# Attention and two MLPs: softplus from ScalarE's table in one pass, and every engine's loops written out

**Profiler page.** How to read it: one execution, slowest core, us unless ns; L and a number is a source line. 1 busy time by engine, 2 the same in 40 slices (tenths; PEclk the granted TensorE clock), 3 DMA queues, 4 the chain that set the end, 5 groups by cost and what they waited for, 6 DMA issues and landing times.

```text
span 750.8 us, 14968 instructions
## 1 busy us (share of the span) xinstructions
PE 703.0 (94%) x5068; PEld 681.3 (91%) x5068; DVE 478.1 (64%) x665; ACT 410.6 (55%) x681; POOL 412.3 (55%) x404
## 2 busy tenths in 40 slices
PE   6989999998779999999989999999888799999998
PEld 6889899987779999999979899989778799999997
DVE  2989999679981165551069999894999412755401
ACT  2977788566753253333149787874767324433420
POOL 5787774067674434444587776622777544444441
PEclk9999999999999999999999999999999899999999
DMA  8326321021223313323826516020212222222221
GB/s 217 93 67 158 94 63 56 1 57 57 65 62 85 98 57 98 84 84 86 228 71 154 122 36 157 0 56 16 70 56 71 74 82 78 75 84 84 85 71 64
DMA packets 28484, 62.18 MB, mean 83 GB/s; under 512 B 3744, under 2 KB 3872, under 8 KB 28448
## 3 DMA queue, kind: packets, MB, share of 16 engines
q1 hardware_dynamic: 27008, 59.26, 28.8%
q10 hardware_dynamic: 1440, 2.43, 0.9%
HBM read 59.31 MB, written 2.36 MB: 82 GB/s over the span
## 4 chain that ended last, share of the span: by engine, by line
PE 47%; PEld 20%; DVE 16%; issue 8%; POOL 4%; ACT 2%; DMA 1%; SPq 0%; DVEq 0%; PEldq 0%; POOLq 0%; ACTq 0%
PE ps L744 8%; PE ps L806 8%; PE ps L803 8%; PE ps L804 8%; PEld ps L803 7%; PEld ps L806 7%; PE ps L731 7%; DVE prob L634 7%; PEld ps L804 6%; PE ps L721 5%; PE ps L722 4%; DVE prob L527 2%; DVE prob L627 2%; DVE prob L625 2%; DMA k_raw<-in_kT 1%
## 5 line engine op out<-in xcount | busy, mean ns | idle before, releaser
L324 POOL TENSOR_TENSOR w_lo<-w_raw,w_hi 128x512 fp32r<-128x512 f32 x136 | 192.5, 1416 | 227.3 <-ACT w_hi L360 218.4
L803 PE MATMUL ps<-xt_hi,w_hi 128*128 128x288 f32 x640 | 180.3, 297 | 16.6 <-DVEq L632 16.6
L804 PE MATMUL ps<-xt_lo,w_hi 128*128 128x288 f32 x640 | 178.4, 294 | 0.0
L803 PEld LDWEIGHTS ps<-xt_hi,w_hi 128*128 128x128 f32 x640 | 120.2, 188 | 20.9 <-issue 20.7
L803 PE MATMUL ps<-big_hi,w_hi 128*128 128x288 f32 x448 | 127.7, 299 | 10.9 <-DVE big_lo L620 6.8
L806 PE MATMUL ps<-xt_hi,w_lo 128*128 128x288 f32 x640 | 136.8, 295 | 0.0
L804 PE MATMUL ps<-big_lo,w_hi 128*128 128x288 f32 x448 | 126.9, 299 | 0.0
L360 ACT CAST w_hi<-w_raw 128x512 fp32r<-128x512 f32 x136 | 83.3, 614 | 75.2 <-PE ps L806 73.7
L804 PEld LDWEIGHTS ps<-xt_lo,w_hi 128*128 128x128 f32 x640 | 120.3, 188 | 0.1
L527 DVE TENSOR_SCALAR_CACHE_REDUCE prob<-ps 128x1152 f32<-128x1152 f32 x72 | 97.6, 1355 | 35.6 <-PE ps L722 32.8
L371 ACT ACTIVATE prob<-prob,neg_max 128x1152 f32<-128x1152 f32 x72 | 91.0, 1263 | 32.4 <-DVE prob L527 32.4
(11 more groups left out here) (69 smaller groups left out, 1092.2 us busy)
## 6 DMA issues: line engine op xcount, KB each, us to landing
w_raw<-in_w_stream SPq DMA_DIRECT2D x136, 256.0 KB, 2.6
k_raw<-in_kT SPq DMA_DIRECT2D x32, 288.0 KB, 4.6
q_raw<-in_qT SPq DMA_DIRECT2D x32, 288.0 KB, 5.9
v_raw<-in_v SPq DMA_DIRECT2D x16, 288.0 KB, 7.6
out_x<-prob ACTq DMA_DIRECT2D x8, 288.0 KB, 2.3
ident<-in_eye ACTq DMA_DIRECT2D x1, 64.0 KB, 1.8
gain<-in_rms_g ACTq DMA_DIRECT2D x1, 2.0 KB, 1.8
```

Source lines behind the costliest of these rows:

```text
L324: g.tensor_tensor(w_lo[:, s, :], w_raw[:, s, :], w_hi[:, s, :].bitcast(F32), ALU.subtract).then_inc(pool_self.sem, 1)
L803: mm(dst[:, half], wh, x_h[:, half], start=start, stop=False)
L804: mm(dst[:, half], wh, x_l[:, half], start=False, stop=False)
```

**Old kernel.**

- median of three runs: 752.67 us
- profiled execution, its own time / span: 752.63 us / 750.8 us
- TensorE busy (matmul): 703.0 us, 94%
- VectorE busy: 478.1 us, 64%
- ScalarE busy: 410.6 us, 55%
- GpSimd busy: 412.3 us, 55%
- mean granted TensorE clock: 0.988

**Reference program.**

```python
def _attn_ref(q, k, v):
    q_pool = q.reshape(B, H, S // 2, 2, D).mean(axis=3)
    scores = 1.0 / np.sqrt(D) * np.matmul(q_pool, k.transpose(0, 1, 3, 2))
    scores = scores - np.max(scores, axis=-1, keepdims=True)
    attn = np.exp(scores)
    attn = attn / (np.sum(attn, axis=-1, keepdims=True) + 1e-09)
    return np.matmul(attn, v)

def _moe_ref(x, w_in, w_out):            # w_in 512 x 2048, w_out 2048 x 512
    h = x @ w_in
    g = np.maximum(h, 0.0) + np.log1p(np.exp(-np.abs(h)))      # softplus
    return g @ w_out

def _moe2_ref(x, w_gate, w_val, w_out, rms_g):    # 512 x 1536, 1536 x 512
    xn = x / np.sqrt(np.mean(x * x, axis=-1, keepdims=True) + 1e-06) * rms_g
    g = xn @ w_gate
    silu = g * (1.0 / (1.0 + np.exp(-g)))
    return silu * (xn @ w_val) @ w_out
```

**Patch.** The loops that ran on the engines' own loop instructions become Python loops, so that the whole program is written out; the counters no longer have to be set back at a loop's turn, and indices are constants. In the up projection, softplus is one ScalarE activation from the accumulators to `log_b[s]`; its Abs, Exp and Ln, VectorE's three passes of correction and sum, and GpSimd's subtraction go. The accumulator is free once that activation is done (`g_raw` takes the place of `h_free`). ScalarE copies the high part after the cast of the same step's weights, and VectorE subtracts the low part. A load of the softplus table set stands at the end of attention in each batch.

```diff
-    def rebase(self, eng):
-        if self.seen:
-            eng.sem_inc(self.sem, -self.seen)
-        self.seen = 0
-
-
-def looper(eng, channels):
-
-
-    @contextmanager
-    def loop(start, end, awaited=None):
-
-        awaited = channels if awaited is None else awaited
-        for c in awaited:
-            c.rebase(eng)
-        others = [c for c in channels if c not in awaited]
-        before = [c.seen for c in others]
-        with eng.Fori(start, end) as i:
-            yield i
-            for c in awaited:
-                c.rebase(eng)
-            assert before == [c.seen for c in others]
-
-    return loop
+    def also(self):
+
+        return Signal(self.sem)
...
+        g_done, log_free = g_raw.also(), g_full.also()
...
-            with loop(0, B):
-                with loop(0, H // 2, heads):
+            for _ in range(B):
+                for _ in range(H // 2):
                     split_pair()
-                for s in range(WR):
-                    weight_lo(s)
-
-                with loop(0, N1 // WR, [f_ready, whi_ok, pool_self]):
-                    for s in range(WR):
-                        weight_lo(s)
-                        pool.wait_ge(f_ready.sem, f_ready.more())
-                        g.tensor_tensor(frac_b[s % 2], exp_b[s % 2], frac_b[s % 2],
-                                        ALU.subtract).then_inc(r_ready.sem, 1)
-                with loop(0, (NW - N1) // WR - 1, [whi_ok, pool_self]):
-                    for s in range(WR):
-                        weight_lo(s)
+                for n in range(NW):
+                    weight_lo(n % WR)
...
+                a.preload_act_table_set("softplus")
...
-                def g_high(n, s):
-                    act.wait_ge(g_raw.sem, g_raw.more())
+                def up1(n, s):
+                    act.wait_ge(h_full.sem, h_full.more())
+                    if n >= WR:
+                        act.wait_ge(log_free.sem, log_free.more())
+                    a.activation(halves(log_b[s]), pair(s), ACT.Softplus).then_inc(g_raw.sem, 1)
+                    weight_hi(s)
+                    act.wait_ge(g_done.sem, g_done.more())
                     a.copy(block(big_hi, n), log_b[s]).then_inc(g_hi.sem, 1)
 
-                def up1(n, s, first=False):
-                    act.wait_ge(h_full.sem, h_full.more())
-                    a.activation(halves(exp_b[s % 2]), pair(s), ACT.Abs).then_inc(act_self.sem, 1)
-                    weight_hi(s)
-                    act.wait_ge(act_self.sem, act_self.more())
-                    a.activation(exp_b[s % 2], exp_b[s % 2], ACT.Exp, scale=-1.0).then_inc(act_self.sem, 1)
-                    act.wait_ge(act_self.sem, act_self.more())
-                    act.sem_inc(e_ready.sem, 1)
-                    a.activation(log_b[s], exp_b[s % 2], ACT.Ln, bias=1.0).then_inc(l_ready.sem, 1)
-                    if not first:
-                        g_high(n - 1, (s - 1) % WR)
-
-                for s in range(WR):
-                    up1(s, s, first=(s == 0))
-                with loop(1, N1 // WR, [h_full, g_raw, act_self, *wraw_in]) as i:
-                    for s in range(WR):
-                        up1(i * WR + s, s)
-
-
-                def gain_of(f):
-                    return gain[:, f:f + 1] if isinstance(f, int) else gain[:, bass.ds(f, 1)]
+                for n in range(N1):
+                    up1(n, n % WR)
+                act.wait_ge(log_free.sem, log_free.more(WR))
...
                 def g_low(n, s):
                     dve.wait_ge(g_hi.sem, g_hi.more())
                     d.tensor_tensor(block(big_lo, n), log_b[s], block(big_hi, n).bitcast(F32),
                                     ALU.subtract).then_inc(g_full.sem, 1)
 
-                def up1(n, s, first=False):
-                    dve.wait_ge(e_ready.sem, e_ready.more())
-                    d.tensor_scalar(frac_b[s % 2], exp_b[s % 2], 1.0, -1.0, ALU.add, ALU.add).then_inc(f_ready.sem, 1)
-                    dve.wait_ge(l_ready.sem, l_ready.more())
-                    d.scalar_tensor_tensor(halves(log_b[s]), pair(s), 0.0, halves(log_b[s]),
-                                           ALU.max, ALU.add).then_inc(dve_self.sem, 1)
-                    if not first:
-                        g_low(n - 1, (s - 1) % WR)
-                    dve.wait_ge(dve_self.sem, dve_self.more())
-                    dve.sem_inc(h_free.sem, 1)
-                    dve.wait_ge(r_ready.sem, r_ready.more())
-                    d.tensor_tensor(log_b[s], log_b[s], frac_b[s % 2], ALU.add).then_inc(g_raw.sem, 1)
-
-                for s in range(WR):
-                    up1(s, s, first=(s == 0))
-                with loop(1, N1 // WR, [e_ready, l_ready, g_hi, r_ready, dve_self]) as i:
-                    for s in range(WR):
-                        up1(i * WR + s, s)
-                g_low(N1 - 1, WR - 1)
-
+                for n in range(N1):
+                    g_low(n, n % WR)
...
-                pe.wait_ge(w_ready.sem, w_ready.more())
-                up(WR - 1, pair(WR - 1), h_full)
-                with loop(1, N1 // WR, [w_ready, h_free]):
-                    for s in range(WR):
-                        pe.wait_ge(w_ready.sem, w_ready.more())
-                        pe.wait_ge(h_free.sem, h_free.more())
-                        up(s, pair(s), h_full)
-
+                for n in range(WR - 1, N1):
+                    pe.wait_ge(w_ready.sem, w_ready.more())
+                    if n >= WR:
+                        pe.wait_ge(g_raw.sem, g_raw.more())
+                    up(n % WR, pair(n % WR), h_full)
 
                 def down1(f, first=False):
-                    pe.wait_ge(h_free.sem, h_free.more())
+                    pe.wait_ge(g_raw.sem, g_raw.more())
                     for s in range(WR):
                         pe.wait_ge(w_ready.sem, w_ready.more())
```

More of the change, by code:

```diff
@@ L1 @@
-from contextlib import ExitStack, contextmanager
+from contextlib import ExitStack
 import concourse.bass as bass
@@ L140, in pair @@
         def pair(s):
[L142 to L145, removed]
+            flat = ps[:, 2 * BANK * s:2 * BANK * (s + 1)]
             return flat.rearrange("p (a c) -> p a c", a=2)[:, :, 0:HALF]
@@ L154, in block @@
         def block(tensor, n):
-            if isinstance(n, int):
-                return tensor[:, n * Q:(n + 1) * Q]
-            return tensor[:, bass.ds(n * Q, Q)]
+            return tensor[:, n * Q:(n + 1) * Q]
         def xblock(tensor, f):
-            if isinstance(f, int):
-                return tensor[:, f, :]
-            return tensor[:, bass.ds(f, 1), :].rearrange("p a q -> p (a q)")
+            return tensor[:, f, :]
         def pt(tensor, par):
@@ L185, in scratch @@
             return prob[:, i * Q:(i + 1) * Q]
-        exp_b, frac_b, log_b = [scratch(0), scratch(1)], [scratch(2), scratch(3)], [scratch(4 + i) for i in range(WR)]
+        log_b = [scratch(4 + i) for i in range(WR)]
         gate_b, val_b = [scratch(0), scratch(1)], [scratch(2), scratch(3)]
@@ L207, in attention_mlp_program @@
         w_ready, w_free = ch("w_ready"), ch("w_free")
-        h_full, h_free = ch("h_full"), ch("h_free")
-        e_ready, l_ready = ch("e_ready"), ch("l_ready")
-        f_ready, r_ready = ch("f_ready"), ch("r_ready")
+        h_full = ch("h_full")
         g_raw, g_hi, g_full = ch("g_raw"), ch("g_hi"), ch("g_full")
+        g_done, log_free = g_raw.also(), g_full.also()
         y_full, y_free = ch("y_full"), ch("y_free")
@@ L228, in _ @@
         def _(sp):
-            loop = looper(sp, [raw_free, wraw_free])
             def load_head(b, h, par):
@@ L234, in load_head @@
                 for half in (slice(0, D), slice(D, P)):
-                    sp.dma_start(k_raw[half, par, :], kT[bass.ds(g * D, D), :]).then_inc(k_in[par].sem, 16)
+                    sp.dma_start(k_raw[half, par, :], kT[g * D:(g + 1) * D, :]).then_inc(k_in[par].sem, 16)
                 for half in (slice(0, D), slice(D, P)):
                     sp.dma_start(q_raw[half, par, :, :].rearrange("p a q -> p (a q)"),
-                                 qT[bass.ds(g * D, D), :]).then_inc(q_in[par].sem, 16)
+                                 qT[g * D:(g + 1) * D, :]).then_inc(q_in[par].sem, 16)
                 sp.dma_start(v_raw[:, par, :, :].rearrange("p j d -> p (j d)"),
-                             v[bass.ds(g * P, P), :]).then_inc(v_in[par].sem, 16)
+                             v[g * P:(g + 1) * P, :]).then_inc(v_in[par].sem, 16)
             def load_weight(n, s):
                 sp.wait_ge(wraw_free.sem, wraw_free.more())
-                rows = w_stream[n * P:(n + 1) * P, :] if isinstance(n, int) else w_stream[bass.ds(n * P, P), :]
-                sp.dma_start(w_raw[:, s, :], rows).then_inc(wraw_in[s].sem, 16)
+                sp.dma_start(w_raw[:, s, :], w_stream[n * P:(n + 1) * P, :]).then_inc(wraw_in[s].sem, 16)
             sp.sem_inc(raw_free.sem, 2)
             sp.sem_inc(wraw_free.sem, WR)
-            with loop(0, B) as b:
```

(71 more changed lines are left out.)

**After the run.** Change in run time: -5.1%.

The kernel after takes 713.52 us (711.49 to 715.09), the kernel before, run beside it, 752.08 us (750.87 to 753.16): a ratio of 0.9486, with a 95% interval of 0.9456 to 0.9516. That is 38.6 us saved. The prediction was 690 us, 682 to 700.

The account below looks back on a forecast made before the run. TensorE was taken to bound the kernel except in the first MLP's up projection, where VectorE held it back. The terms were 752.7 - 58.2 - 3 + 2 - 2 = 691; the forecast was 690 us, between 682 and 700.

Parts of the forecast that it names:

- The main cause: First MLP's up projection: VectorE busy throughout with four passes per softplus block, TensorE working 12.48 of 15.00 us.
- the pace after: Up projection, first batch: TensorE runs through 324 matmuls at 0.131 us, 42.5 us; other engines stay below 3.15 us a block.
- the time before that was set against it: First batch, 152.04 to 223.65: 71.6 us against 42.5 of matmuls, so 29.1 us saved, 58.2 in two batches.
- the clock: Granted clock fell after TensorE's pauses, to 0.95 and 0.81; without pauses some 3 us more back.
- the table loads: Ahead of the last attention steps: two new loads of 1.28 us each on ScalarE, counted as 2 us lost.
- the loops: Written-out loops outside the up projection change little; perhaps 2 us saved at attention's loop turns.
- The other side: Up projection: softplus and copies share no table set, two loads (2.6 us) per block, about 765 us; chance of slower 0.03.

Follow-up runs that it names:

- run 15: Not a run label: the words "had run 15 of the 16 products" say TensorE ran 90 matmuls of its first down block in the kernel before.

**Why the prediction was right in its cause and wrong in its size.**

**The main cause, as measured.** In the up projection of the first MLP, VectorE's four passes per block of softplus set the pace, 4.2 us a block where TensorE needs 3.15, and TensorE waited for it. With only the correction passes of VectorE and GpSimd left out, and everything else as before, the kernel took 716.9 us instead of 752.7, and TensorE worked for the whole of 165 to 180 us instead of for 12.48 us of the 15. With the one pass of the change in the looped kernel, an Abs standing in for the table's softplus, it took 717.3 instead of 753.4. The change itself gives 713.5 instead of 752.1.

**Right: the pace after.** The prediction counted 324 matmuls at 0.131 us from the first read of the accumulators to the down projection, 42.5 us. The trace after has 42.5 us in either batch (152.86 to 195.32 and 501.90 to 544.36), TensorE busy throughout, since ScalarE's three passes of a block (softplus 0.652 us, casts 0.614 and 0.678) sum to 1.94 us against TensorE's 3.15.

**Wrong: the time before that was set against it.** "From the first accumulator read at 152.04 to the first down-projection weight load at 223.65 is 71.6 us", said the prediction, and it counted 324 matmuls of TensorE in that stretch. But 223.65 was not the first load; it was the end of TensorE's last wait. The first down matmul had started at 206.21: TensorE waits for one block of softplus at a time, so that it had run 15 of the 16 products of its first down block, 90 matmuls, while VectorE was still behind. With them the stretch holds 414 matmuls, 54.2 us at 0.131 each, and 71.6 - 54.2 leaves 17.4 us to be had a batch, not 29.1. Measured were 17.8 us in batch one (11.7 up to the first down matmul, 6.1 in the first down block, which no longer waits for the last blocks of softplus) and 18.2 in batch two, 36.0 against 58.2 us forecast for both. That difference of 22 us is the miss. (The prediction's own sum, 752.7 - 58.2 - 3 + 2 - 2, is 691.5, and it then said 690.)

Two runs show that the work done ahead made it. With TensorE held until all 16 blocks were ready the kernel before took 774.7 us and the kernel after 723.0, 51.7 us apart instead of 38.6. In that pair the stretch that the prediction meant is 70.4 and 45.9 us in either batch, 24.5 apart. Of the 4.6 us that then still lack to 29.1, the kernel after spends 3.4 on its own last block, which the wait brings into the open (a pause of 3.25 us), and 1.2 are the sooner end of the stretch in the kernel before.

The trace before had a number to hold against the forecast. TensorE's waits for VectorE there were 18.0 and 6.8 us, 24.8 in all, while the sum asked for 58.2 us from them. All idle time of TensorE in the two stretches of both batches was 26.9 us (8.8 and 4.5 in batch one, 9.1 and 4.5 in batch two). The rest of the 36.0 is that matmuls between pauses take longer: the same 324 were busy for 45.34 us before and 42.40 after, at a granted clock of 1.00 both times; a part is the slower clock behind the last waits.

**Right in kind, too small: the clock.** The prediction expected some 3 us back from a clock that no longer falls after pauses. After the last waits for softplus the granted clock was 0.50 (the third number from the right, behind the stretch and the busy time of each engine):

```profile
224.10:227.40 3.30, 3.30 (x16) 3.30 (x15) 1.44 (x3) 1.90 (x3) 2.00 (x3) 0.50 0.29 79
589.40:596.00 6.60, 5.81 (x24) 5.81 (x25) 2.33 (x4) 2.89 (x5) 3.99 (x3) 0.50 0.36 117
```

In the kernel after it is 1.00 in the whole down projection. At 0.50 half of these 9.9 us is lost, so that about 5 us came back, an estimate from these rows. 2.8 us are seen in the rest of the down projection, with the same matmuls and no wait in either kernel (48.20 to 47.44 us in batch one, 49.47 to 47.45 in batch two); the others lie inside the 6.1 and 6.4 us of the first down blocks.

**Nearly right: the table loads.** Forecast at 2 us for both. The load of 1.28 us stands in line between two of ScalarE's passes that feed TensorE, and the last attention steps went from 18.17 to 19.46 and from 18.17 to 19.47 us: 2.6 us. Every profiled kernel with the load has 19.5 us there and every one without it 18.2. The Trainium skill, "ScalarE: Activation LUTs", section "What ACT_TABLE_LOAD costs", has about 1,283 ns for the load, and the trace agrees (1,283). By its further 1,380 ns of drain the two would have cost an estimated 5.3 us; the trace has the next copy start 0.01 us after the load, and the stage grew by the load alone.

**About right, perhaps too small: the loops.** Forecast at 2 us, at attention's loop turns. With nothing but the loops written out the kernel took 748.6 us instead of 753.4, 4.8 us less (interval of the ratio 0.9915 to 0.9954). With softplus in one pass 36.0 us were saved with the loops kept and 38.6 with them written out, 2.6 us more, with intervals that overlap. Most of it lies where batch two begins: 110.0 us become 106.3 from the first gate block to the first scores. A pause of 2.03 us before attention's first matmul is gone, and the matmuls behind it no longer run at half the clock, 1.0 us; the last 0.7 of those 3.7 us were not traced. Attention's own scores in batch two took 117.1 us before and 120.6 after. The kernel after with only the wait for all 16 blocks added took 118.7 there, so some 1.9 of these 3.5 us belong to the one execution that was profiled and not to the change. The other looped kernels took 117.8 to 118.1, so at most 1.6 us can be a cost of the written-out program, and whether they are stays open.

**The other side was not met.** The strongest way to a slower kernel was two table loads for every block. The trace after has one softplus load per batch, and ScalarE goes from softplus to the copies of the weights and back with none between.

**What to carry to other kernels.**

Before a stretch is compared with the sum of its matmuls, count every matmul that ran in it: find the first start of the next stage's matmuls and not the end of the last wait (here 17.4 us earlier), and hold the saving against the idle time that the engine's waits show. Consumers that wait for one block at a time hide a slow producer, and what they hide is not there to be won. When several engines share a chain, drop the passes of one of them in an experiment: here leaving out three passes of correction on VectorE and GpSimd brought 35.8 us, with ScalarE's five passes per block left as they were.

**What the runs showed that was not expected.**

VectorE's subtraction of one shape had two durations, and which one it had went with GpSimd. In the kernel before, `big_lo` took about 1.5 us, and the last addition of softplus 1.84, each beside a subtraction of GpSimd's; two lines of VectorE and two of GpSimd, from their timelines:

```profile
172.08 1.46 DVE L620 TENSOR_TENSOR big_lo<-prob,big_hi 128x576 f32 x1
173.46 1.84 DVE L634 TENSOR_TENSOR prob<-prob 128x576 f32<-128x576 f32 x1
...
171.51 1.41 POOL L343 TENSOR_TENSOR prob<-prob 128x576 f32<-128x576 f32 x1 [1.07 <-DVE prob L625]
173.02 1.67 POOL L324 TENSOR_TENSOR w_lo<-w_raw,w_hi 128x512 fp32r<-128x512 f32 x1
```

With the correction left out the same `big_lo` starts when GpSimd is not at work, and takes 0.76 us:

```profile
171.93 0.76 DVE L616 TENSOR_TENSOR big_lo<-prob,big_hi 128x576 f32 x1
...
169.97 1.29 POOL L324 TENSOR_TENSOR w_lo<-w_raw,w_hi 128x512 fp32r<-128x512 f32 x1 [1.61 <-ACT w_hi L357]
172.89 1.29 POOL L324 TENSOR_TENSOR w_lo<-w_raw,w_hi 128x512 fp32r<-128x512 f32 x1 [1.63 <-ACT w_hi L357]
```

By the Trainium skill, "SBUF — State Buffer", section "Who interferes with whom", an operation of VectorE with two inputs in SBUF contends with one of GpSimd that reads SBUF, and the port pair they share is an exclusive lock. The rows agree: both of VectorE's long passes overlap one of GpSimd's and end 0.6 us after it (173.54 against 172.92, 175.30 against 174.69). With both at 0.76 us, VectorE's step would sum to 0.45 + 0.74 + 0.76 + 0.76 = 2.71 us, less than TensorE's 3.15, an estimate from these rows by which the clash, and not the number of passes, made VectorE the bound. No run kept all the passes and moved only GpSimd's work, so this is argued and not shown.
